# Hash attention with two feed-forward nets: the start, the hand-over and the last tile rearranged

## The diff under test

Five things change. At the start a small exponential on ScalarE loads the function table after the projection's DMAs are issued and before the rows are waited for. The projection is loaded twice side by side into a blanked 128 x 44 tile and signed there with one multiplication by a tile of ones and minus ones, so that three VectorE operations replace eight. SyncE loads the second head's rows behind the first move of high halves, and the values behind the first placing. At the hand-over to the nets `wi_high(2)` and `wi_low(2)` come earlier, each pair operation of GpSimd stands between `wi_low(u)` and `wo_low(u)` (the last parts one unit later), and `first(0)` is issued ahead of the transpositions of its step. Of the last block ScalarE copies three tiles and VectorE the fourth in two halves, each with its own store.

```diff
@@ -115,7 +115,8 @@
         alike = sb("alike", [P, NU])
         inv = sb("inv", [P, NH, 2, QT])
         q_scale = sb("q_scale", [P, 1])
-        proj_raw = sb("proj_raw", [P, BITS])
+        proj_raw = sb("proj_raw", [P, ZR])
+        proj_sign = sb("proj_sign", [P, ZR])
         proj_w = sb("proj_w", [P, 2, P], F32R)
         threshold = sb("threshold", [ZR, 1])
         weight = sb("weight", [ZR, 1])
@@ -133,6 +134,7 @@
         raw_loaded, v_loaded = sems(2, "raw_loaded"), sems(2, "v_loaded")
         proj_loaded, sb_loaded = sem("proj_loaded"), sem("sb_loaded")
         consts_done, cols_done, proj_step = sem("consts_done"), sem("cols_done"), sem("proj_step")
+        proj_blank, signs_done, table_loaded = sem("proj_blank"), sem("signs_done"), sem("table_loaded")
         scaled, hi_done, lo_done = sem("scaled"), sem("hi_done"), sem("lo_done")
         first_hi, first_lo, first_parts, first_bits = sem("first_hi"), sem("first_lo"), sem("first_parts"), sem("first_bits")
         z_ready, bits_done = sem("z_ready"), sem("bits_done")
@@ -230,6 +232,7 @@
                 sp.wait_ge(first_hi, 1)
                 sp.wait_ge(hi_done, 1)
                 sp.dma_start(words(x[top, 1]), words(hi[bottom])).then_inc(placed, 16)
+                load_raw(1)
                 sp.wait_ge(first_lo, 1)
                 sp.wait_ge(lo_done, 1)
                 sp.dma_start(words(y[bottom, 0]), words(lo[top])).then_inc(placed, 16)
@@ -275,13 +278,23 @@
 
             def store(blk):
                 for m in range(KT):
-                    sp.wait_ge(copied_act if m < 2 else copied_dve, blk * 2 + m % 2 + 1)
+                    last = blk == NBLK - 1
+                    if last and m == KT - 1:
+
+                        for c in range(2):
+                            cols = slice(c * (DM // 2), (c + 1) * (DM // 2))
+                            sp.wait_ge(copied_dve, blk * 2 + c + 1)
+                            sp.dma_start(out[blk, m, :, cols], result[:, m, cols]).then_inc(stored, 16)
+                        continue
+                    if m < 2 or last:
+                        sp.wait_ge(copied_act, blk * 2 + m + 1)
+                    else:
+                        sp.wait_ge(copied_dve, blk * 2 + m - 1)
                     sp.dma_start(out[blk, m], result[:, m]).then_inc(stored, 16)
 
             load_raw(0)
-            load_raw(1)
+            place_first()
             load_v(0)
-            place_first()
             sp.dma_start(s_col[:], s.partition_broadcast(P)).then_inc(sb_loaded, 16)
             sp.dma_start(b_col[:], b.partition_broadcast(P)).then_inc(sb_loaded, 16)
             load_raw(2)
@@ -316,7 +329,7 @@
                 if blk >= 1 and at == 0:
                     store(blk - 1)
             store(NBLK - 1)
-            sp.wait_ge(stored, NBLK * KT * 16)
+            sp.wait_ge(stored, (NBLK * KT + 1) * 16)
 
         @block.gpsimd
         def _(pool):
@@ -473,20 +486,21 @@
             wi_low(1)
             flags(NH - 1)
             inverses(NH - 1)
+            wi_low(2)
             wo_low(1)
 
 
             pair = NH // 2 - 2
             for u in range(2, NUNIT):
-                wi_low(u)
-                wo_low(u)
+                if u > 2:
+                    wi_low(u)
                 if u == 2:
                     normalise(pair)
                 if u == 3:
                     mean_of_values(pair)
                 if u == 4:
                     add_mean(pair)
-                if u == 6:
+                if u == 7:
                     x_low(pair)
                 if u == 8:
                     add_rest(pair + 1)
@@ -496,8 +510,9 @@
                     mean_of_values(pair + 1)
                 if u == 11:
                     add_mean(pair + 1)
-                if u == 13:
+                if u == 14:
                     x_low(pair + 1)
+                wo_low(u)
 
         @block.scalar
         def _(act):
@@ -565,7 +580,7 @@
 
             def read_acc(done):
                 net, blk = divmod(done, NBLK)
-                for m in range(KT if net == 0 else 2):
+                for m in range(KT if net == 0 else 2 if blk < NBLK - 1 else 3):
                     if m < 3:
                         act.wait_ge(acc_ready, done * 3 + m + 1)
                     else:
@@ -578,9 +593,13 @@
                             act.wait_ge(stored, blk * KT * 16)
                         sc.activation(result[:, m], acc[m][:], ACT.Copy).then_inc(copied_act, 1)
 
-            for rows in (slice(0, HD), slice(HD, P)):
-                sc.dma_start(proj_raw[rows], proj).then_inc(proj_loaded, 16)
+            act.wait_ge(proj_blank, 1)
+            for rows, col in ((slice(0, HD), 0), (slice(HD, P), KROW)):
+                to = proj_raw[rows, col:col + 2 * BITS].rearrange("p (a n) -> p a n", a=2)
+                sc.dma_start(to, proj).then_inc(proj_loaded, 16)
+
             act.wait_ge(cols_done, 2)
+            sc.activation(act_raw[0][:, 0:1], q_scale[:], ACT.Exp).then_inc(table_loaded, 1)
             act.wait_ge(raw_loaded[0], 16)
             sc.activation(hi[:, 0:HALF], raw[0][:, 0:HALF], ACT.Copy, scale=q_scale[:]).then_inc(first_hi, 1)
             sc.activation(x_qk[0][0:HD, 0], raw[0][0:HD], ACT.Copy, scale=q_scale[0:HD]).then_inc(first_parts, 1)
@@ -606,11 +625,12 @@
                     wi_high(1)
             act.wait_ge(sb_loaded, 32)
             hidden(0)
+            wi_high(2)
             read_products(NH - 1, 0)
             wo_high(1)
             read_products(NH - 1, 1)
             for u in range(1, NUNIT):
-                if u + 1 < NUNIT:
+                if 2 < u + 1 < NUNIT:
                     wi_high(u + 1)
                 hidden(u)
                 if u % NF == 0:
@@ -649,18 +669,23 @@
                 vec.tensor_tensor(pt_lo[:, *blocks(n)], turned_at(n), words(pt_hi[:, *blocks(n)]), ALU.subtract
                                   ).then_inc(pt_lo_done, 1)
 
+            vec.memset(proj_raw[:], 0.0).then_inc(proj_blank, 1)
             vec.memset(q_scale[0:HD], SCALE).then_inc(cols_done, 1)
             vec.memset(q_scale[HD:P], 1.0).then_inc(cols_done, 1)
+
+            vec.memset(proj_sign[0:HD, 0:BITS], 1.0).then_inc(signs_done, 1)
+            vec.memset(proj_sign[0:HD, BITS:ZR], -1.0).then_inc(signs_done, 1)
+            vec.memset(proj_sign[HD:P, 0:KROW + BITS], -1.0).then_inc(signs_done, 1)
+            vec.memset(proj_sign[HD:P, KROW + BITS:ZR], 1.0).then_inc(signs_done, 1)
             dve.wait_ge(consts_done, 1)
+            dve.wait_ge(signs_done, 4)
             dve.wait_ge(proj_loaded, 32)
-            signed = ((slice(0, HD), slice(0, BITS), 1.0), (slice(0, HD), slice(BITS, 2 * BITS), -1.0),
-                      (slice(HD, P), slice(KROW, KROW + BITS), -1.0), (slice(HD, P), slice(KROW + BITS, ZR), 1.0))
-            for rows, cols, sign in signed:
-                vec.tensor_scalar(proj_w[rows, 0, cols], proj_raw[rows], sign, None, ALU.mult).then_inc(proj_step, 1)
-            dve.wait_ge(proj_step, 4)
-            for rows, cols, sign in signed:
-                vec.scalar_tensor_tensor(proj_w[rows, 1, cols], proj_raw[rows], sign, words(proj_w[rows, 0, cols]),
-                                         ALU.mult, ALU.subtract).then_inc(proj_step, 1)
+            vec.tensor_tensor(proj_raw[:], proj_raw[:], proj_sign[:], ALU.mult).then_inc(proj_step, 1)
+            dve.wait_ge(proj_step, 1)
+            vec.tensor_copy(proj_w[:, 0, 0:ZR], proj_raw[:]).then_inc(proj_step, 1)
+            dve.wait_ge(proj_step, 2)
+            vec.tensor_tensor(proj_w[:, 1, 0:ZR], proj_raw[:], words(proj_w[:, 0, 0:ZR]), ALU.subtract
+                              ).then_inc(proj_step, 1)
             dve.wait_ge(consts_done, 9)
             for c, done in ((0, first_lo), (1, lo_done)):
                 cols = slice(c * HALF, (c + 1) * HALF)
@@ -720,12 +745,16 @@
                 else:
                     if blk:
                         dve.wait_ge(stored, blk * KT * 16)
-                    for m in range(2, 4):
-                        if m < 3:
-                            dve.wait_ge(acc_ready, done * 3 + m + 1)
-                        else:
-                            dve.wait_ge(second_done, (done + 1) * NF)
-                        vec.tensor_copy(result[:, m], acc[m][:]).then_inc(copied_dve, 1)
+                    if blk < NBLK - 1:
+                        dve.wait_ge(acc_ready, done * 3 + 3)
+                        vec.tensor_copy(result[:, 2], acc[2][:]).then_inc(copied_dve, 1)
+                        dve.wait_ge(second_done, (done + 1) * NF)
+                        vec.tensor_copy(result[:, 3], acc[3][:]).then_inc(copied_dve, 1)
+                    else:
+                        dve.wait_ge(second_done, NUNIT)
+                        for c in range(2):
+                            cols = slice(c * (DM // 2), (c + 1) * (DM // 2))
+                            vec.tensor_copy(result[:, 3, cols], acc[3][:, cols]).then_inc(copied_dve, 1)
 
```

(10 more changed lines are left out.)

## The program it belongs to

```python
def _attn_ref(q, k, v, proj):
    q_bits = (np.einsum('bhsd,dk->bhsk', q, proj) > 0).astype(np.int64)
    k_bits = (np.einsum('bhsd,dk->bhsk', k, proj) > 0).astype(np.int64)
    powers = 2 ** np.arange(n_bits)
    mask = (q_bits * powers).sum(-1)[:, :, :, None] == (k_bits * powers).sum(-1)[:, :, None, :]
    scores = np.where(mask, scale * np.matmul(q, k.transpose(0, 1, 3, 2)), -1000000000.0)
    attn = np.exp(scores - np.max(scores, axis=-1, keepdims=True))
    attn = attn / (np.sum(attn, axis=-1, keepdims=True) + 1e-09)
    return np.matmul(attn, v)
...
x = attention, heads joined: (1536, 512)
x = (s * np.maximum(x @ w_in, 0.0) ** 2 + b) @ w_out
h = x @ w_in2
out = (h * np.clip(h + 3.0, 0.0, 6.0) / 6.0) @ w_out2
```

## Where the time went without the edit

| | before |
|---|---|
| median of 3 runs | 785.26 us (785.01 to 785.28) |
| the profiled execution | 785.28 us, span 783.5 us |
| TensorE matmul busy | 762.7 us, 97% of the span |
| VectorE, ScalarE, GpSimd busy | 46%, 55%, 53% |
| chain that ended last | PE 88%, POOL 5%, issue 2%, ACT, DMA, DVE and SPq 1% each |
| one load of a head's rows, 384 KB (x16) | 3.6 us from issue to landing, median |

### One profiled run, no edit

How to read it: one execution, slowest core, us unless ns; L and a number is a source line. 1 busy time by engine, 2 the same in 40 slices (tenths; PEclk the granted TensorE clock), 3 DMA queues, 4 the chain that set the end, 5 groups by cost and what they waited for, 6 DMA issues and landing times.

```text
span 783.5 us, 10774 instructions
## 1 busy us (share of the span) xinstructions
PE 762.7 (97%) x3744; PEld 649.3 (83%) x3744; DVE 360.2 (46%) x512; ACT 427.2 (55%) x782; POOL 416.5 (53%) x390
## 2 busy tenths in 40 slices
PE   4999999999999999999999999999999999999998
PEld 3898999999988777788888888888888888888886
DVE  4888888888886323342322423232222322232222
ACT  3677787787787444454444544454444444444443
POOL 3355677587565677745454454444544445444451
PEclk9999999999999999999999999999999999999999
DMA  5577769769872363333333434333333443343321
GB/s 152 138 177 180 165 150 206 168 155 202 177 177 61 81 158 89 94 94 96 107 94 94 107 85 105 95 94 107 87 104 94 148 106 84 106 148 95 106 69 54
DMA packets 50197, 94.20 MB, mean 120 GB/s; under 512 B 11064, under 2 KB 13112, under 8 KB 50144
## 3 DMA queue, kind: packets, MB, share of 16 engines
q1 hardware_dynamic: 49984, 93.51, 46.4%
q10 hardware_dynamic: 160, 0.00, 0.0%
HBM read 66.06 MB, written 3.24 MB: 88 GB/s over the span
## 4 chain that ended last, share of the span: by engine, by line
PE 88%; POOL 5%; issue 2%; ACT 1%; DMA 1%; DVE 1%; SPq 1%; ACTq 0%; POOLq 0%; DVEq 0%
PE ring L818 31%; PE out_acc L801 9%; PE ring L842 8%; PE trans L842 8%; PE trans L782 8%; PE trans L840 7%; PE ring L840 7%; PE ring L771 4%; PE ring L770 4%; PE out_acc L752 2%; POOL wi_lo L408 1%; POOL wo_lo L413 1%; DMA y_qk<-lo 1%; DMA proj_raw<-in_proj 1%; POOL lo L343 0%
## 5 line engine op out<-in xcount | busy, mean ns | idle before, releaser
L413 POOL TENSOR_TENSOR wo_lo<-w_raw,wo_hi 128x512 fp32r<-128x512 f32 x96 | 124.6, 1298 | 256.7 <-ACT wo_hi L547 256.7
L818 PE MATMUL ring<-x_hi,wi_hi 128*128 128x512 f32 x384 | 150.4, 392 | 2.6 <-POOL wi_lo L408 2.4
L818 PE MATMUL ring<-x_hi,wi_lo 128*128 128x512 f32 x384 | 149.5, 389 | 0.0
L818 PE MATMUL ring<-x_lo,wi_hi 128*128 128x512 f32 x384 | 149.5, 389 | 0.0
L554 ACT ACTIVATE act_raw<-ring 128x512 f32<-128x512 f32 x96 | 57.4, 598 | 139.8 <-PE ring L818 139.8
L408 POOL TENSOR_TENSOR wi_lo<-w_raw,wi_hi 128x512 fp32r<-128x512 f32 x96 | 127.4, 1327 | 4.5 <-ACT wi_hi L541 4.5
L511 ACT ACTIVATE probs<-ring,neg_max 128x768 f32<-128x768 f32 x96 | 86.8, 904 | 59.7 <-DVE neg_max L639 59.5
L639 DVE TENSOR_REDUCE neg_max<-ring 128x1 f32<-128x768 f32 x96 | 91.7, 955 | 37.5 <-PE ring L771 36.0
L698 DVE SCALAR_TENSOR_TENSOR act_raw<-act_raw,s_col 128x512 f32<-128x512 f32 x48 | 43.6, 909 | 140.1 <-ACT act_raw L554 140.1
L701 DVE SCALAR_TENSOR_TENSOR act_raw<-act_raw,ring 128x512 f32<-128x512 f32 x48 | 33.0, 688 | 156.3 <-ACT act_raw L554 156.3
L649 DVE TENSOR_TENSOR pt_lo<-trans,pt_hi 128x512 fp32r<-128x512 f32 x144 | 93.9, 680 | 3.6 <-ACT pt_hi L519 3.6
(11 more groups left out here) (95 smaller groups left out, 1321.8 us busy)
## 6 DMA issues: line engine op xcount, KB each, us to landing
w_raw<-in_w_in SPq DMA_DIRECT2D x96, 256.0 KB, 2.8
w_raw<-in_w_out SPq DMA_DIRECT2D x96, 256.0 KB, 2.6
raw<-in_qk SPq DMA_DIRECT2D x16, 384.0 KB, 3.6
y_qk<-lo SPq DMA_DIRECT2D x32, 192.0 KB, 5.1
inv_rows<-inv_dram SPq DMA_DIRECT2D x16, 384.0 KB, 5.1
x_qk<-hi SPq DMA_DIRECT2D x31, 192.0 KB, 4.2
y_qk<-hi SPq DMA_DIRECT2D x30, 192.0 KB, 4.8
v_raw<-in_v SPq DMA_DIRECT2D x16, 192.0 KB, 3.8
```

Source lines behind the costliest of these rows:

```text
L413: g.tensor_tensor(wo_lo[u % 2][:], w_raw[:, (2 * u + 1) % RW], words(wo_hi[u % 2][:]), ALU.subtract).then_inc(wo_lo_done, 1)
L818: m = mm(hid[u % 2], a[u % 2][:, w], c[:, x], start=n == 0, stop=n == 3 * KT - 1)
```

## Expected

TensorE was taken to carry the time, hardly ever waiting between the start and the last tile. Start 1.6, middle 2.3 and end 0.1 us sum to 4.0 us, so 781.3 us, range 779.9 to 783.6 us.

## On the chip

Change in run time: -0.93%.

The changed kernel takes 778.26 us (777.89 to 778.89) against 785.40 us before, the medians of six executions each; the ratio is 0.9907, 95% interval 0.9895 to 0.992, a gain of 6.3 to 8.2 us. The profiled execution took 778.56 us, its span is 776.8 us instead of 783.5.

The account below looks back on a forecast made before the run.

Parts of the forecast that it names:

- The middle term: Hand-over: TensorE's four listed waits for GpSimd's input remainder, 2.4 us, nearly vanish once pair operations move and wi_lo comes first; 2.3 us.
- VectorE's result has slack: Hand-over: VectorE may be held up where the pair operations now stand, but its result has slack; no size given.
- The start: Before the first score product: earlier table load, three operations instead of eight, two transfers not competing with the projection; 1.6 us.
- The low split: Start: VectorE's low split, at 7.53 us before, was estimated to start about 1.9 us earlier.
- The give-back that was foreseen: Start: second rows travel just ahead of the low halves, so of about 1.9 us only 1.6 us is counted.
- The end: Last tile: halving adds a store issue, which about eats the shorter copy and transfer; 0.1 us gain.
- The slow side: Low halves wait out a 3.6 us load, start loses 2.0 us, TensorE's waits move to output remainder; 787.3 us; slower 0.04.
- an earlier start would by itself dissolve the restarts: Hand-over, start-alone forecast: if stall clusters are a matter of phase, an earlier start changes them, gain above 1.6 us; no chance given.

## Looking back

### Why the prediction was wrong

The forecast was 781.3 us, 779.9 to 783.6, a gain of 4.0 us: 1.6 at the start, 2.3 at the hand-over, 0.1 at the end. The kernel took 778.26 us. The direction was right, and so was where the gain would arise. The middle term was mis-sized, and one of its parts was left out.

**Main cause: the hand-over.** GpSimd's pair operations, which finish the last two pairs of heads, stood in front of the next unit's input remainder, the low part of the weights of its first product, and TensorE restarted late in seven units. Moving the pair operations behind that remainder, making the third unit's remainder earlier and issuing the first unit's first product ahead of the last transpositions gave a kernel of 780.11 us against 785.40, ratio 0.9929, with start and end as before. By the ratios that is 5.6 us of 7.3 us, and it takes the stretch from the second unit's first product to the last matmul from 526.75 to 521.90 us, within 0.01 us of the changed kernel.

**The step that failed: "I count 2.3 us", from the listed waits of 2.4 us.** By the starts of the matmuls the same restarts cost 4.84 us. The list undercounts in three ways. A matmul of 512 columns starts every 0.227 us but is shown 0.39 us long, so each restart loses 0.16 us that counts as busy. Three of the seven restarts, with starts 0.45 to 0.47 us apart, show no wait at all. And the matmul behind a restart starts a further 0.11 us late, with spacings of 0.23 to 0.24 us for some matmuls more. The seven gaps themselves sum to 3.7 us, the matmul behind each to 0.8, the spacing to about 0.3. The busy time said so too: TensorE's went from 762.7 to 760.2 us with the same 3,744 matmuls, 2.5 us beside the 2.4 us of listed waits. The Trainium skill states in "Perfetto Trace Analysis", section "Tensor Engine Instruction (MATMUL, LD_WEIGHTS)", that the end of a matmul is estimated in the profile and not observed. No run here shows when a matmul ends; the starts, 0.227 us apart, are what the price was taken from.

Of these 4.84 us, 4.13 came with the pair operations moved alone, and 0.81 with the third unit's remainder made earlier alone. Their sum, 4.94, is about the 4.84 of both together. What moving the pair operations alone leaves is mostly one new restart of 0.34 us (and 0.11 behind it): VectorE's remainder, 1.90 us long beside a pair operation instead of 0.75, came too late for the second product. The forecast that VectorE's result has slack held in the kernels with both changes and not in this one: in the changed kernel VectorE's multiplication still takes 2.17 us beside a pair operation, but its remainder ends at 265.83 us and the second product starts, in step, at 266.73.

**A term that was not counted.** The first product issued ahead of the transpositions fills a wait for their remainder: alone it brought the second unit's first product 0.99 us nearer to the first score product. The forecast left it out.

**The start: 1.6 us forecast, about 1.5 us measured.** In the trace of the changed kernel the first score product came 1.24 us early, and about 0.9 us were left at the hand-over. With the start changed alone it came 1.61 us early in the trace, where a fall of TensorE's clock then took 1.1 us back. Compared at the same mean granted clock, executions with the start changed alone were 1.4 to 1.5 us faster than the kernel before (medians 783.66 against 785.19 us at 0.999 to 1.000, 784.74 against 786.17 us at 0.998). With the 4.84 and 0.99 us of the hand-over that makes up the whole gain of 7.1 us between the medians, so this term was about right.

The low split came 1.70 us earlier (1.9 forecast). 1.28 us of it is the projection's arrival: it was used at 4.29 us, and at 5.46 us when the second rows and the values were loaded ahead of the first placing again. From arrival to the split the three operations take 1.54 us, the eight took 1.96. The early table load alone looks to be worth little, since the high half was ready at 5.87 us before and at 4.42 us after, and the split had to wait for the projection until 5.83 us anyway; it was not tried alone. The give-back that was foreseen is there, but its size varies. In the changed kernel the hash bits were done at 10.58 us, and the low halves, moved beside the second rows, took 4.16 us from the first issue to the score product that needs them. With the start changed alone the same moves took 3.72 us, and with the old order of the loads 3.57 us (until GpSimd used them). A further 0.3 us was lost in the changed kernel's trace at 26 us: TensorE waited 0.6 us, 0.17 us before, for the third head's low half. GpSimd could start on that head's split only when the second head's low halves had been moved, at 23.04 us, 1.01 us earlier than before.

**The end: 0.1 us forecast, nothing measured.** From the start of the last matmul to the end of the span it is 4.00 us before and 4.03 us after. SyncE is done with issuing the stores 1.79 us behind that start instead of 1.48, and the half-size last transfer about makes up for it: it lands 1.84 us behind that, the full one before 2.12 us.

**The rivals.** The slow side (787.3 us) needed the low halves to wait out a whole load; they took up to 0.6 us longer. That an earlier start would by itself dissolve the restarts is ruled out: with the start changed alone all seven stayed.

Open: the early table load, the three operations and the end were not tried alone. Why TensorE's clock rises and falls at different times in kernels with the same first instructions, which decides about 1 us, is not shown.

### What to carry to other kernels

Price a stall of a streaming engine by the distance between starts against the usual distance, not by the listed idle time: here 2.4 us of waits were 4.84 us of starts. Where one engine works for the bottleneck and for others, put long work that nothing needs soon behind the operation that the bottleneck needs next, and check that a neighbour slowed by it still has slack. A lead gained at the start is only worth what the next limit lets through: in the changed kernel's trace the moves of the second head's low halves let 1.0 of 1.24 us through. And compare single executions only at the same granted clock: here executions at a mean clock of 0.998 took about 1.0 us longer than those at 1.000, two thirds of the start's gain.

### Unexpected on the hardware

A lead in the first heads can turn against itself. With the start changed alone, TensorE waited 1.09 us, from 24.1 to 25.2 us, and the granted clock then fell to 0.50 from 26 to 28 us (0.86 over the next 4 us), which took back about 1.1 us. With the pair operations moved alone, whose start is that of the kernel before, the same happened (0.78 from 26 to 28 us, 0.68 from 28 to 32) behind a wait of 1.17 us, while the kernel before kept 1.00 behind one of 0.17 us.

What differed first is when the clock rose from the lower level to the higher, which the starts of the matmuls show: those of 384 columns stand 0.32 us apart, then 0.17 to 0.18. It rose 8.0 us behind the first score product in both traces with the fall, and 8.5 to 10.1 us behind it in the six without. Where it rose early, TensorE came early to the third head's low half and waited longer for it. The Trainium skill says in "TensorE: Matmul & The Clock Gate", "What's actually happening", that the ramp varies from run to run of one kernel. These traces agree, as far as kernels with the same first instructions stand for one: the five that start like the kernel before rose 8.0 to 10.1 us behind their first score product.

Beside GpSimd, small VectorE operations took up to several times as long. The cast of 128 x 44 elements took 1.03 us beside GpSimd's work in the changed kernel and 0.19 us with none beside it. The multiplication by the signs took 0.32, 0.67 and 1.18 us in three traces, each time beside a GpSimd operation, and each time it ended 0.05 us behind the end of one; a subtraction of the same shape with GpSimd idle took 0.20 us.
